# An attention, MoE and mixing chain on one core: head 0 split on three engines, its sums scanned in place, second weights loaded in sixteen parts, and second products ahead of the first at superblock 1

## The chip, the core and the metric

The kernel runs on one core of a Trainium2 chip. Its engines are TensorE (PE, with its weight loads PEld), VectorE (DVE), ScalarE (ACT), GpSimd (POOL) and SyncE (SP), which issues all DMAs. The metric is device time in microseconds (us), from the start of an execution to its end.

## The reference

Three stages follow each other: causal attention over 32 heads (4 batches of 8) of 576 rows and 64 columns with a bias from running sums, an MLP with layer norm, and an MLP after a low-rank mixing of the tokens.

```python
scores = scale * np.matmul(q, k.transpose(0, 1, 3, 2))
s_pos = np.maximum(s, 0.0)
cum = np.cumsum(s_pos, axis=-1)
bias = -(cum[:, :, :, None] - cum[:, :, None, :])
scores = np.where(causal, -1000000000.0, scores + np.minimum(bias, 0.0))
attn = softmax(scores); x = attn @ v                      # 32 heads, 576 x 64
x = x + np.maximum(layer_norm(x, g_ln) @ w_ch1, 0.0) @ w_ch2      # 2304 x 512, hidden 2048
u = x + ((x.transpose(0, 2, 1) @ U) @ V).transpose(0, 2, 1)       # rank 32
out = u + np.maximum(u @ w_ch1b, 0.0) @ w_ch2b
```

## The kernel before

Each engine has its own instruction list written by hand, and semaphores tie them together; there is no scheduler. Every fp32 operand of a product is split in a high part (rounded) and a low part (the remainder), and a product is three matmuls.

**Heads.** Head u uses buffer p = u % 2. SP loads q and k (`load_qk`), values (`load_v`) and the running sums of the head, broadcast to 128 partitions (`load_sums`, tile `cum_b`). The sums of all 32 heads come first: DVE clamps and scales `s_rows` (L1044), scans it to `cum` (L1047), SP stores that to DRAM and loads it back broadcast. POOL splits q and k (`split_scores`: L529 the high parts, L531 the low part of q, L533 the low part of k) and the values (`split_values`, L521 and L523), one head after another, two heads ahead of PE. PE's `scores` waits for `qk_lo_done`, DVE adds the sums and takes the row's least value (`bias_and_max`, L1059), ACT takes the exponential, PE transposes (L624), ACT and DVE split the transposed tile (L870, L1066), PE multiplies with the values (L645 to L647). A head has five query tiles, i = 0 to 4. SP's list for a head is: sums of u + 2, q and k of u + 3, values of u + 1, the store of u - 1; each waits for what frees its buffer. `load_v(u)` waits for `v_split`, POOL's split of the head before.

**Second weights.** `w2_f` (2048 x 512, 4 MB) is loaded by `load_second` in four parts of 1 MB, two behind head 0's list and two behind head 1's. POOL rounds and subtracts it in sixteen parts during the heads (L511, L516).

**MLPs.** 2304 tokens are worked in ten superblocks of 2 or 4 tiles of 128 rows (`NT`), each with eight groups g (`QN` = 8) of 256 hidden columns. A superblock with 2 tiles is plain (`up_plain`); one with 4 uses seven block products (`up_first`, `up_second`) and sums of weight blocks that POOL forms two groups ahead (`sums`, L548 to L555). Group 8 is the first of superblock 1, and the first with the seven-product form. The second products of a group (`down`, L754 to L756) run one group later; in a formed group they stand between the two halves: `up_first(g)`, `down(g-1, 0)`, `up_second(g)`, `down(g-1, 1)`. The inputs of superblock 1 are split by ACT (L947, L950) and DVE (`z_low`, L1166 and L1170) during group 7. DVE's list in a formed group is: L1251, L1254, L1256, the low parts of the next group's weights (L1141, L1142), the extra work of `prepare` (at group 8 `add_residual`, L1192), L1269, L1272, L1273, L1275, L1145, L1146, and the late part of `prepare` (a second `add_residual` at group 8). POOL splits the mixing matrices U and V at g == QN (L585 to L591); PE first needs them in group 9 (`mix_tokens`).

Of the kernel before, what the change touches and what calls it, by code (L numbers as in the profile page):

```python
# [5 lines left out]
F32 = mybir.dt.float32  # L6
# [92 lines left out]
def chain_kernel(nc, q, k, v, s, g_ln, wa1, wa2, U, V, wb1, wb2, out):  # L99
    ctx = ExitStack()  # L100
    with ctx:
# [45 lines left out]
        start = ExitStack()  # L147
        with start:
            s_rows = sbuf("s_rows", [HEADS, S], F32, start)
            ones = sbuf("ones", [HEADS, S], F32, start)  # L150
            cum = sbuf("cum", [HEADS, S], F32, start)
            mask = sbuf("mask", [P, P], F32, start)
        with ExitStack() as alias:
# [69 lines left out]
        ident_set, ident_done, mask_done = sem("ident_set"), sem("ident_done"), sem("mask_done")  # L223
        const_b_done, pads_done, ones_done = sem("const_b_done"), sem("pads_done"), sem("ones_done")
        s_loaded, s_pos_done, cum_done, cum_stored = sem("s_loaded"), sem("s_pos_done"), sem("cum_done"), sem("cum_stored")
        qk_loaded, v_loaded = [sem(f"qk_loaded{p}") for p in range(2)], sem("v_loaded")
        c_loaded = [sem(f"c_loaded{p}") for p in range(2)]
        x_stored = sem("x_stored")
# [13 lines left out]
        w2a_loaded = [sem(f"w2a_loaded{c}") for c in range(JC // KC)]  # L242
# [85 lines left out]

        @block.sync
        def _(sp):  # L330
            sp.dma_start(s_rows[:], s.rearrange("b h s -> (b h) s")).then_inc(s_loaded, 16)

            def whole_tiles(flat, u):
                return flat[bass.ds(u * S, FULL), :].rearrange("(t p) d -> p t d", p=P)

# [6 lines left out]
            def load_qk(u, p):  # L342

                waits_apart(sp, (qk_lo_done, 2 * (u - 1)))
                for a, src in enumerate((q, k)):
                    sp.dma_start(qk_raws[p][:, a], src[bass.ds(u, 1)].rearrange("a p s -> (a p) s")).then_inc(qk_loaded[p], 16)

# [75 lines left out]
                sp.dma_start(tiles_of(u_dram, TILE0[n] + 2 * half, 2), x_in[:]).then_inc(u_stored, 16)  # L423

            load_qk(0, 0)
            load_qk(1, 1)

            sp.wait_ge(cum_done, 1)
            sp.dma_start(cum_dram, cum[:]).then_inc(cum_stored, 16)
            sp.wait_ge(cum_stored, 16)  # L430
            for p in range(2):
                load_sums(p, p)

            sp.wait_ge(pads_done, 1)
            load_v(0)
            load_qk(2, 0)
            sp.dma_start(gain[:], g_ln.rearrange("(a n) -> a n", a=1).partition_broadcast(P)).then_inc(gain_loaded, 16)

            def load_second(j):
                sp.dma_start(w2_f[:, j:j + KC], wa2[j * P:(j + KC) * P, :].rearrange("(j p) n -> p j n", p=P)).then_inc(w2a_loaded[j // KC], 16)  # L440

            head_alone(0, 0, first=True)
            load_second(0)
            load_second(KC)
            head_alone(0, 1)
            load_second(2 * KC)
            load_second(3 * KC)
            with sp.Fori(1, LAST_M - 1) as m:
                head_alone(m, 0)
                head_alone(m, 1)  # L450
            head_alone(LAST_M - 1, 0)
            load_input(0, 0)
            load_raw(0)
            head_alone(LAST_M - 1, 1)
            load_raw(1)
            head_alone(LAST_M, 0)
            head_alone(LAST_M, 1)
# [37 lines left out]
        def _(pool):  # L495
# [11 lines left out]

            def round_second(j):

                waits_apart(pool, (w2a_loaded[j // KC], 16))  # L510
# [14 lines left out]
            def split_scores(u):  # L525

                p = u % 2
                waits_apart(pool, (qk_loaded[p], 32 * (u // 2) + 32), (scores_done, QT * (u - 1)))
                pool.tensor_scalar(qk_his[p][:, :, 0:S], qk_raws[p][:], 1.0, 1.0, ALU.mult, ALU.mult).then_inc(qk_hi_done, 1)  # L529
                pool.wait_ge(qk_hi_done, u + 1)  # L530
                pool.tensor_tensor(qk_his[p][D:P, 0, 0:S], qk_raws[p][D:P, 0], qk_his[p][D:P, 0, 0:S].bitcast(F32), ALU.subtract).then_inc(qk_lo_done, 1)  # L531
                pool.wait_ge(qk_lo_done, 2 * u + 1)
                pool.tensor_tensor(k_los[p][:], qk_raws[p][:, 1], qk_his[p][:, 1, 0:S].bitcast(F32), ALU.subtract).then_inc(qk_lo_done, 1)  # L533
# [41 lines left out]
            for g in range(NG):  # L575
# [3 lines left out]
                if g == 0:  # L579
                    pool.wait_ge(y1_done, 1)  # L580
                    pool.memset(u_raw[:], 0.0).then_inc(pad_zeroed, 1)
                    pool.memset(v_pad[:], 0.0).then_inc(pad_zeroed, 1)
                if g == QN:
                    pool.wait_ge(u_loaded, 4 * 16)
                    pool.tensor_tensor(u_pad[:, :, 0], u_raw[:], one[:].unsqueeze(2).to_broadcast([P, PT, 2 * RANK]), ALU.mult).then_inc(u_hi_done, 1)  # L585
                    pool.wait_ge(u_hi_done, 1)
                    pool.tensor_tensor(u_pad[:, :, 1], u_raw[:], u_pad[:, :, 0].bitcast(F32), ALU.subtract).then_inc(u_split, 1)
                    pool.wait_ge(v_pad_loaded, 4 * 16)
                    pool.tensor_tensor(v_hi[:], v_pad[:], one[:].to_broadcast([P, 2 * S]), ALU.mult).then_inc(v_pad_hi_done, 1)
                    pool.wait_ge(v_pad_hi_done, 1)  # L590
                    pool.tensor_tensor(v_lo[:], v_pad[:], v_hi[:].bitcast(F32), ALU.subtract).then_inc(v_pad_split, 1)  # L591
# [4 lines left out]
        def _(pe):  # L596
# [236 lines left out]
            times_values(*LAST_HEAD, 0)  # L833
            times_values(*LAST_HEAD, 1)
            for g in range(NG):
                if form(g):
                    up_first(g)
                    down(g - 1, 0)
                    up_second(g)
                    down(g - 1, 1)  # L840
                else:
                    up_plain(g)
                    if g > 0:
                        down(g - 1, 0)
                        down(g - 1, 1)
# [7 lines left out]
        def _(act):  # L853
# [174 lines left out]
        def _(dve):  # L1028
# [11 lines left out]
            dve.wait_ge(pads_done, 1)  # L1040
            nc.vector.memset(v2[:, :, 0, D:D + 1].bitcast(F32), 1.0).then_inc(ones_done, 1)
            nc.vector.memset(sum_eps[D:D + 1], 1.0e-9).then_inc(eps_set, 1)
            dve.wait_ge(s_loaded, 16)
            nc.vector.tensor_scalar(s_rows[:], s_rows[:], 0.0, UNSCALE, ALU.max, ALU.mult).then_inc(s_pos_done, 1)  # L1044
            dve.wait_ge(s_pos_done, 1)

            nc.vector.tensor_tensor_scan(cum[:], ones[:], s_rows[:], 0.0, ALU.mult, ALU.add).then_inc(cum_done, 1)  # L1047

            def bias_and_max(m, p, i):

# [1 line left out]
                w = width(i)  # L1052
                to, least = prob_of(i)
                if i == 0:
                    dve.wait_ge(c_loaded[p], 16 * (m + 1))
# [253 lines left out]
```

## Time and profile before

| | |
|---|---|
| median of 3 runs | 1063.88 us (1060.95 to 1065.18) |
| the profiled execution | 1060.33 us, its span 1058.5 us |
| mean granted TensorE clock | 0.994 |
| PE busy | 1031.0 us (97%) |
| DVE, ACT, POOL busy | 730.9, 497.4, 449.0 us (69%, 47%, 42%) |
| DMA | 122.90 MB, 116 GB/s over the span |

The span is what the profiler recorded from the first to the last instruction; 1.8 us of the execution lie around it. PE's busy share is modelled for pipelined matmuls, so where time is lost is read from the gaps before PE's instructions and from the granted clock, not from the share.

### The profile page before, as it was taken

To read this page: it belongs to the slowest core of one execution; us is meant where nothing else is said; L and a number is where in the kernel's file an instruction comes from. 1 tells how busy PE (TensorE), PEld (TensorE's weight loads), DVE (VectorE), ACT (ScalarE), POOL (GpSimd) and SP (SyncE) were. 2 spreads that over 40 slices of the span, in tenths; PEclk is the share of its full clock that TensorE was granted. 3 is DMA by queue.
4 is the path that set the end of the run, shared out by engine and by line. 5 is a ranking of instruction groups with operands and counts; after the bars stand their busy time and mean duration, and the time that the engine had idled before them with its cause. 6 is when DMAs were issued, how large, how long until landed. Compare 5 with 4: busy or idle time off the path is not lost.

```text
span 1058.5 us, 19764 instructions
## 1 busy us (share of the span) xinstructions
PE 1031.0 (97%) x6776; PEld 903.4 (85%) x6776; DVE 730.9 (69%) x1513; ACT 497.4 (47%) x977; POOL 449.0 (42%) x473
## 2 busy tenths in 40 slices
PE   6899999999899999999999999999999999999998
PEld 5688888878789888988998898889889888898987
DVE  5677777784785787687678668857656765866543
ACT  5688888873433453444444336435233333432321
POOL 7799999961363324243232233233322243323000
PEclk9999999999999999999999999999999999999999
DMA  7766666645223132212312532432331332132141
GB/s 234 252 180 176 173 176 173 175 135 155 93 78 101 40 111 90 80 61 80 120 60 80 189 110 100 127 123 70 100 120 62 118 102 98 61 109 91 61 139 40
DMA packets 117860, 122.90 MB, mean 116 GB/s; under 512 B 44000, under 2 KB 84960, under 8 KB 117792
## 3 DMA queue, kind: packets, MB, share of 16 engines
q1 hardware_dynamic: 117792, 121.99, 37.4%
q8 instruction: 43, 0.70, 0.3%
q14 instruction: 25, 0.20, 0.1%
HBM read 103.01 MB, written 18.95 MB: 115 GB/s over the span
## 4 chain that ended last, share of the span: by engine, by line
PE 91%; DVE 4%; DMA 2%; ACT 1%; issue 1%; POOL 1%; SPq 0%; DVEq 0%; POOLq 0%; ACTq 0%
PE ps_up L708 10%; PE ps_up L709 10%; PE ps_up L710 10%; PE ps_acc L755 7%; PE ps_acc L754 7%; PE ps_acc L756 7%; PE ps_s L755 5%; PE ps_s L754 5%; PE ps_s L756 5%; PE ps_s L613 4%; PE ps_up L624 3%; PE ps_x L647 2%; PE ps_x L646 2%; PE ps_x L645 2%; PE ps_up L691 2%; PE ps_acc L613 2%
## 5 line engine op out<-in xcount | busy, mean ns | idle before, releaser
L708 PE MATMUL ps_up<-z,w 128*128 128x256 f32 x896 | 255.9, 286 | 4.6 <-DVE z L1166 3.7
L709 PE MATMUL ps_up<-z,w 128*128 128x256 f32 x896 | 254.6, 284 | 0.0
L710 PE MATMUL ps_up<-z,w 128*128 128x256 f32 x896 | 254.5, 284 | 0.0
L548 POOL TENSOR_TENSOR w_f<-raw 128x256 f32<-128x256 f32 x64 | 68.8, 1074 | 410.3 <-DMA raw<-in_moe_w_ch 410.3
L708 PEld LDWEIGHTS ps_up<-z,w 128*128 128x128 f32 x896 | 172.6, 193 | 10.5 <-DVE z L1166 4.1
L709 PEld LDWEIGHTS ps_up<-z,w 128*128 128x128 f32 x896 | 172.7, 193 | 5.1
L710 PEld LDWEIGHTS ps_up<-z,w 128*128 128x128 f32 x896 | 173.0, 193 | 0.0
L754 PE MATMUL ps_acc<-w_hi,h 128*128 128x512 f32 x320 | 126.7, 396 | 1.9 <-DVE x_res L1192 1.9
L755 PE MATMUL ps_acc<-w_lo,h 128*128 128x512 f32 x320 | 126.9, 396 | 0.0
L756 PE MATMUL ps_acc<-w_hi,h 128*128 128x512 f32 x320 | 126.4, 395 | 0.0
L1022 ACT ACTIVATE h<-cs 128x768 fp32r<-128x768 f32 x64 | 54.1, 846 | 126.0 <-DVE cs L1273 126.0
L865 ACT ACTIVATE prob<-prob,neg_max 128x128 f32<-128x128 f32 (+4 forms) x160 | 96.4, 604 | 29.8 <-DVE neg_max L1059 23.6
L1275 DVE SCALAR_TENSOR_TENSOR h<-cs,h 128x768 fp32r<-128x768 f32 x64 | 67.1, 1049 | 58.3 <-ACT h L1022 58.3
L1020 ACT ACTIVATE h<-ps_up 128x256 fp32r<-128x256 f32 x64 | 24.5, 383 | 171.4 <-PE ps_up L710 171.4
L755 PE MATMUL ps_s<-w_lo,h 128*128 128x512 f32 x256 | 101.4, 396 | 0.0
L754 PE MATMUL ps_s<-w_hi,h 128*128 128x512 f32 x256 | 101.3, 396 | 0.0
L756 PE MATMUL ps_s<-w_hi,h 128*128 128x512 f32 x256 | 101.0, 394 | 0.0
L1059 DVE CUSTOM_DVE_ANT_0 prob<-ps_s,cum_b 128x128 f32<-128x128 f32 (+3 forms) x128 | 62.4, 488 | 38.5 <-PE ps_s L615 34.2
L1010 ACT ACTIVATE sp<-ps_up 128x256 f32<-128x256 f32 x64 | 24.5, 383 | 115.7 <-PE ps_up L710 115.3
L756 PEld LDWEIGHTS ps_acc<-w_hi,h 128*128 128x128 f32 x320 | 59.9, 187 | 14.5
L754 PEld LDWEIGHTS ps_acc<-w_hi,h 128*128 128x128 f32 x320 | 60.4, 189 | 13.6 <-DVE x_res L1192 2.3
L755 PEld LDWEIGHTS ps_acc<-w_lo,h 128*128 128x128 f32 x320 | 60.5, 189 | 10.6
(162 smaller groups left out, 2480.4 us busy)
## 6 DMA issues: line engine op xcount, KB each, us to landing
raw<-in_moe_w_ch SPq DMA_DIRECT2D x80, 512.0 KB, 3.6
qk_raw<-in_q SPq DMA_DIRECT2D x32, 288.0 KB, 3.9
qk_raw<-in_k SPq DMA_DIRECT2D x32, 288.0 KB, 4.4
cum_b<-cum_dram SPq DMA_DIRECT2D x32, 288.0 KB, 4.1
x_in<-x_dram SPq DMA_DIRECT2D x18, 512.0 KB, 4.1
u_dram<-x_in SPq DMA_DIRECT2D x9, 512.0 KB, 2.8
v_raw<-in_v SPq DMA_DIRECT2D x32, 128.0 KB, 3.2
w_f<-in_moe_w_ch SPq DMA_DIRECT2D x4, 1024.0 KB, 8.1
```

The costliest lines, as they stand in the source:

```text
L548: pool.tensor_tensor(to[:, I5, 1], a21, a22, ALU.add).then_inc(s1_done, 1)
L613: last = nc.tensor.matmul(bank, q2[:, i * P:(i + 1) * P], kk[:, lo:hi], start=(n == 0), stop=(n == 1 and not diag))
L708: nc.tensor.matmul(bank, w_hi, z_hi, start=(start and c == 0), stop=False, skip_group_check=True)
L709: nc.tensor.matmul(bank, w_hi, z_lo, start=False, stop=False, skip_group_check=True)
L710: last = nc.tensor.matmul(bank, w_lo, z_hi, start=False, stop=(stop and c == 1), skip_group_check=True)
L754: nc.tensor.matmul(acc[t], h_hi, w2_hi[:, j], start=(j == 0), stop=False)
L755: nc.tensor.matmul(acc[t], h_hi, w2_lo[:, j], start=False, stop=False)
L756: last = nc.tensor.matmul(acc[t], h_lo, w2_hi[:, j], start=False, stop=(j == JC - 1))
L865: nc.scalar.activation(at[:, 0:w], at[:, 0:w], ACT.Exp, bias=least, scale=-1.0).then_inc(exp_done, 1)
L1022: nc.scalar.activation(h[:, g % 2, 0, HT:4 * HT], cs[:], ACT.Relu).then_inc(hy_hi_done, 1)
L1059: nc.vector.tensor_tensor_reduce(out=like(to[:, 0:w]), in0=scored, in1=like(cum_b[p][:, 0:w]), scale=-SCALE, scalar=3.0e38, op0=ALU.add, o ...
L1275: nc.vector.scalar_tensor_tensor(out=h_lo[:, HT:4 * HT], in0=cs[:], scalar=0.0, in1=h_hi[:, HT:4 * HT].bitcast(F32), op0=ALU.max, op1=ALU. ...
```

## The change

Head 0's inputs are first in SP's list. The sums of heads 0 and 1 no longer come by way of DRAM: SP broadcasts rows 0 and 1 of s straight into `cum_b`, and DVE clamps and scans them there (`own_sums`). Head 0's split goes to ACT (high parts), DVE (low part of q) and POOL (low part of k). The second weights come in sixteen parts of 256 KB, spread over the heads, and SP's loop over heads is written out. At group 8 the second products of group 7 stand ahead of the first ones. POOL splits U and V at g == 5.

```diff
-            ones = sbuf("ones", [HEADS, S], F32, start)
+            ones = sbuf("ones", [P, S], F32, start)
...
-            sp.dma_start(s_rows[:], s.rearrange("b h s -> (b h) s")).then_inc(s_loaded, 16)
+            s_flat = s.rearrange("b h s -> (b h) s")
...
+                if isinstance(u, int) and u == 2:
+                    sp.wait_ge(q_first_done, 1)
...
             load_qk(0, 0)
+            sp.dma_start(cum_b[0][:], s_flat[0:1, :].partition_broadcast(P)).then_inc(c_loaded[0], 16)
+            sp.dma_start(s_rows[:], s_flat).then_inc(s_loaded, 16)
             load_qk(1, 1)
-
+            sp.dma_start(cum_b[1][:], s_flat[1:2, :].partition_broadcast(P)).then_inc(c_loaded[1], 16)
+
+            sp.wait_ge(pads_done, 1)
+            load_v(0)
             sp.wait_ge(cum_done, 1)
             sp.dma_start(cum_dram, cum[:]).then_inc(cum_stored, 16)
+            load_qk(2, 0)
             sp.wait_ge(cum_stored, 16)
-            for p in range(2):
-                load_sums(p, p)
-
-            sp.wait_ge(pads_done, 1)
-            load_v(0)
-            load_qk(2, 0)
...
-                sp.dma_start(w2_f[:, j:j + KC], wa2[j * P:(j + KC) * P, :].rearrange("(j p) n -> p j n", p=P)).then_inc(w2a_loaded[j // KC], 16)
...
+                sp.dma_start(w2_f[:, j], wa2[j * P:(j + 1) * P, :]).then_inc(w2a_loaded[j], 16)
+
+            for u in range(HEADS):
+                head_alone(u // 2, u % 2, first=(u == 0))
+                if u < 2:
+                    load_second(u)
+                if u % 2 == 0 and u // 2 + 2 < JC:
+                    load_second(u // 2 + 2)
...
@@ gpsimd, split_scores @@
+                if u == 0:
+                    waits_apart(pool, (qk_hi_done, 1))
+                    pool.tensor_tensor(k_los[0][:], qk_raws[0][:, 1], qk_his[0][:, 1, 0:S].bitcast(F32), ALU.subtract).then_inc(qk_lo_done, 2)
+                    return
...
-                if g == QN:
+                if g == 5:
                     pool.wait_ge(u_loaded, 4 * 16)
...
@@ tensor @@
+                    if isinstance(u, int) and u == 0:
+                        pe.wait_ge(q_first_done, 1)
                     pe.wait_ge(qk_lo_done, 2 * u + 2)
...
-                if form(g):
+                if g == QN:
+                    down(g - 1, 0)
+                    down(g - 1, 1)
+                    up_first(g)
+                    up_second(g)
+                elif form(g):
...
@@ scalar @@
+            act.wait_ge(qk_loaded[0], 32)
+            nc.scalar.activation(qk_his[0][:, :, 0:S], qk_raws[0][:], ACT.Copy).then_inc(qk_hi_done, 1)
...
@@ vector @@
+            def own_sums(u):
+
+                dve.wait_ge(c_loaded[u], 16)
+                nc.vector.tensor_scalar(cum_b[u][:], cum_b[u][:], 0.0, UNSCALE, ALU.max, ALU.mult).then_inc(own_pos_done, 1)
+                dve.wait_ge(own_pos_done, u + 1)
+                nc.vector.tensor_tensor_scan(cum_b[u][:], ones[:], cum_b[u][:], 0.0, ALU.mult, ALU.add).then_inc(own_sums_done, 1)
+
+            own_sums(0)
+            dve.wait_ge(qk_hi_done, 1)
+            nc.vector.tensor_tensor(qk_his[0][D:P, 0, 0:S], qk_raws[0][D:P, 0], qk_his[0][D:P, 0, 0:S].bitcast(F32), ALU.subtract)\
+                .then_inc(q_first_done, 1)
             dve.wait_ge(s_loaded, 16)
...
             for i in range(2):
                 bias_and_max(0, 0, i)
+            own_sums(1)
             attention(dve, head_alone)
```

DVE's list at the start, from its last small memset to the third tile of head 0, before; `s_rows` and `cum` hold all heads' inputs and sums, and the L1059 rows are `bias_and_max`:

```order
L1042 MEMSET sum_eps 1x1
L1044 TENSOR_SCALAR s_rows<-s_rows 32x576
L1047 SCALAR_TENSOR_TENSOR cum<-ones,s_rows 32x576
L1059 ISA prob_0,neg_max<-ps_s,cum_b 128x128
L1059 ISA neg_max 128x1
L1059 ISA prob,neg_max<-ps_s,cum_b 128x256
L1059 ISA neg_max 128x1
L1059 ISA prob_0,neg_max<-ps_s,cum_b 128x384
```

The same stretch of the change, where L1056 and L1058 are `own_sums`, L1062 is the low part of head 0's q, and `bias_and_max` is L1083:

```order
L1052 MEMSET sum_eps 1x1
L1056 TENSOR_SCALAR cum_b<-cum_b 128x576
L1058 SCALAR_TENSOR_TENSOR cum_b<-ones,cum_b 128x576
L1062 TENSOR_TENSOR qk_hi<-qk_raw,qk_hi 64x576
L1065 TENSOR_SCALAR s_rows<-s_rows 32x576
L1068 SCALAR_TENSOR_TENSOR cum<-ones,s_rows 32x576
L1083 ISA prob_0,neg_max<-ps_s,cum_b 128x128
L1083 ISA neg_max 128x1
L1083 ISA prob,neg_max<-ps_s,cum_b 128x256
L1083 ISA neg_max 128x1
L1056 TENSOR_SCALAR cum_b<-cum_b 128x576
L1058 SCALAR_TENSOR_TENSOR cum_b<-ones,cum_b 128x576
```

Ahead of head 0's first tile DVE now has five passes where it had two, and two more stand between its second and third tile.

POOL's list between the `sums` of group 10 and those of group 11, before; L585 to L591 split U (`u_raw`) and V (`v_pad`):

```order
L555 TENSOR_TENSOR w_f<-raw,w_f 128x256
L585 TENSOR_TENSOR u_pad<-u_raw,one 128x9x64
L587 TENSOR_TENSOR u_pad<-u_raw,u_pad 128x9x64
L589 TENSOR_TENSOR v_hi<-v_pad,one 128x1152
L591 TENSOR_TENSOR v_lo<-v_pad,v_hi 128x1152
L548 TENSOR_TENSOR w_f<-raw 128x256
```

The place in the change where the same four (L586 to L592 there) stand, ahead of the `sums` of group 8:

```order
L539 TENSOR_TENSOR rstd<-var_eps,neg_half 128x2 x2
L586 TENSOR_TENSOR u_pad<-u_raw,one 128x9x64
L588 TENSOR_TENSOR u_pad<-u_raw,u_pad 128x9x64
L590 TENSOR_TENSOR v_hi<-v_pad,one 128x1152
L592 TENSOR_TENSOR v_lo<-v_pad,v_hi 128x1152
L549 TENSOR_TENSOR w_f<-raw 128x256
```

They moved from behind three formed groups' sums to ahead of the first.

## Rows read from the trace of the kernel before

**Rows 1.** Busy time by stretch: length, engines' busy us, granted clock, DMA share, GB/s.

```profile
3.50:5.00 1.50, 0.00 (x0) 0.00 (x0) 0.98 (x1) 0.00 (x0) 0.00 (x0) 1.00 1.04 407
...
50.30:220.00 169.70, 169.70 (x1390) 139.81 (x1390) 132.36 (x431) 136.81 (x303) 157.02 (x153) 1.00 0.67 179
285.00:292.00 7.00, 3.32 (x16) 3.32 (x16) 6.23 (x6) 3.01 (x6) 1.40 (x2) 0.76 0.17 48
```

**Rows 2.** Chain of work, start of the span: start us, us, what.

```profile
0.75 0.40 SPq L331
...
1.66 3.34 DMA qk_raw<-in_k
```

**Rows 3.** Timeline of the start: start us, us, engine, line, operation.

```profile
2.65 0.45 DVE L1044 TENSOR_SCALAR s_rows<-s_rows 32x576 f32<-32x576 f32 x1 [0.45 <-DMA s_rows<-in_s]
3.13 1.35 DVE L1047 TENSOR_TENSOR_SCAN cum<-ones,s_rows 32x576 f32<-32x576 f32 x1
...
5.25 1.15 POOL L529 TENSOR_SCALAR qk_hi<-qk_raw 128x1152 fp32r<-128x1152 f32 x1 [3.31 <-DMA qk_raw<-in_k]
...
7.96 1.40 POOL L533 TENSOR_TENSOR k_lo<-qk_raw,qk_hi 128x576 fp32r<-128x576 f32 x1
...
9.50 0.45 PE L613 MATMUL ps_s<-qk_hi 128*128 128x128 f32 x1 [9.50 <-POOL k_lo L533]
...
12.08 0.56 DVE L1059 CUSTOM_DVE_ANT_0 prob<-ps_s,cum_b 128x384 f32<-128x384 f32 x1 [0.54 <-PE ps_s L615]
...
14.55 0.85 PE L624 MATMUL ps_pt<-ident_f,prob 128*128 128x128 f32 x3
```

**Rows 4.** Groups of ACT by form: busy us, mean ns of one.

```profile
L917 ACT ACTIVATE w<-raw 128x1024 fp32r<-128x1024 f32 x16 | 16.8, 1051 | 0.0
```

**Rows 5.** Two DVE lines by themselves: ns min/median/max, first and last start.

```profile
L1142 DVE TENSOR_TENSOR w<-raw,w x64: 414/419/964, 284.9 to 986.0; 128x256 fp32r<-128x256 f32 x64
...
L1146 DVE TENSOR_TENSOR w<-raw,w x64: 676/684/2591, 288.9 to 992.2; 128x512 fp32r<-128x512 f32 x64
```

**Rows 6.** DVE's timeline, groups 8 and 9.

```profile
289.49 1.75 DVE L1170 TENSOR_TENSOR z<-zf,z 128x1536 fp32r<-128x1536 f32 x1
...
295.06 0.96 DVE L1142 TENSOR_TENSOR w<-raw,w 128x256 fp32r<-128x256 f32 x1
...
301.09 2.59 DVE L1146 TENSOR_TENSOR w<-raw,w 128x512 fp32r<-128x512 f32 x1
```

**Rows 7.** POOL's timeline, the same groups.

```profile
294.28 1.46 POOL L549 TENSOR_TENSOR w_f<-raw 128x256 f32<-128x256 f32 x1
...
300.85 2.28 POOL L589 TENSOR_TENSOR v_hi<-v_pad,one 128x1152 fp32r<-128x1152 f32 x1
```

**Rows 8.** PE's timeline in the heads: first transpose of heads 2, 3 and 5.

```profile
24.76 0.28 PE L624 MATMUL ps_up<-ident_f,prob 128*128 128x128 f32 x1
...
31.49 0.28 PE L624 MATMUL ps_pt<-ident_f,prob 128*128 128x128 f32 x1
...
50.28 0.28 PE L624 MATMUL ps_pt<-ident_f,prob 128*128 128x128 f32 x1
```

**Rows 9.** POOL's timeline in head 2: split of its values.

```profile
31.34 0.46 POOL L521 TENSOR_SCALAR v<-v_raw 128x320 fp32r<-128x320 f32 x1 [3.94 <-DMA v_raw<-in_v]
```

**Rows 10.** PE's timeline, groups 8 to 10.

```profile
288.68 0.58 PE L708 MATMUL ps_up<-z,w 128*128 128x256 f32 x1 [3.68 <-DVE z L1166]
...
304.34 0.50 PE L754 MATMUL ps_acc<-w_hi,h 128*128 128x512 f32 x1 [1.87 <-DVE x_res L1192]
...
313.23 0.28 PE L708 MATMUL ps_up<-z,w 128*128 128x256 f32 x1
...
316.09 0.40 PE L754 MATMUL ps_acc<-w_hi,h 128*128 128x512 f32 x1
...
318.89 0.28 PE L708 MATMUL ps_up<-z,w 128*128 128x256 f32 x1
```

**Rows 11.** DVE's timeline in group 5: low part of a plain group's weights.

```profile
271.02 1.23 DVE L1135 TENSOR_TENSOR w<-raw,w 128x1024 fp32r<-128x1024 f32 x1 [0.53 <-ACT w L917]
```

More of the change, by code:

```diff
@@ L225, in chain_kernel @@
         s_loaded, s_pos_done, cum_done, cum_stored = sem("s_loaded"), sem("s_pos_done"), sem("cum_done"), sem("cum_stored")
+        own_pos_done, own_sums_done, q_first_done = sem("own_pos_done"), sem("own_sums_done"), sem("q_first_done")
         qk_loaded, v_loaded = [sem(f"qk_loaded{p}") for p in range(2)], sem("v_loaded")
@@ L241, in chain_kernel @@
         w1_hi_b_done, w1_lo_b_done = sem("w1_hi_b_done"), sem("w1_lo_b_done")
-        w2a_loaded = [sem(f"w2a_loaded{c}") for c in range(JC // KC)]
+        w2a_loaded = [sem(f"w2a_loaded{j}") for j in range(JC)]
         w2a_hi_done, w2a_lo_done = sem("w2a_hi_done"), sem("w2a_lo_done")
@@ L425, in _ @@
             load_qk(0, 0)
+            sp.dma_start(cum_b[0][:], s_flat[0:1, :].partition_broadcast(P)).then_inc(c_loaded[0], 16)
+            sp.dma_start(s_rows[:], s_flat).then_inc(s_loaded, 16)
             load_qk(1, 1)
+            sp.dma_start(cum_b[1][:], s_flat[1:2, :].partition_broadcast(P)).then_inc(c_loaded[1], 16)
+            sp.wait_ge(pads_done, 1)
+            load_v(0)
             sp.wait_ge(cum_done, 1)
             sp.dma_start(cum_dram, cum[:]).then_inc(cum_stored, 16)
+            load_qk(2, 0)
             sp.wait_ge(cum_stored, 16)
-            for p in range(2):
-                load_sums(p, p)
-            sp.wait_ge(pads_done, 1)
-            load_v(0)
-            load_qk(2, 0)
             sp.dma_start(gain[:], g_ln.rearrange("(a n) -> a n", a=1).partition_broadcast(P)).then_inc(gain_loaded, 16)
             def load_second(j):
-                sp.dma_start(w2_f[:, j:j + KC], wa2[j * P:(j + KC) * P, :].rearrange("(j p) n -> p j n", p=P)).then_inc(w2a_loaded[j // KC], 16)
[L442 to L457, printed above, removed]
+                sp.dma_start(w2_f[:, j], wa2[j * P:(j + 1) * P, :]).then_inc(w2a_loaded[j], 16)
[5 more added lines that the diff above has]
+                    load_second(u // 2 + 2)
+                if u == HEADS - 4:
+                    load_input(0, 0)
+                    load_raw(0)
+                if u == HEADS - 3:
+                    load_raw(1)
             for g in range(NG):
@@ L508, in round_second @@
             def round_second(j):
-                waits_apart(pool, (w2a_loaded[j // KC], 16))
+                waits_apart(pool, (w2a_loaded[j], 16))
                 pool.tensor_scalar(w2_hi[:, j], w2_f[:, j], 1.0, 1.0, ALU.mult, ALU.mult).then_inc(w2a_hi_done, 1)
@@ L1045, in _ @@
             dve.wait_ge(s_pos_done, 1)
-            nc.vector.tensor_tensor_scan(cum[:], ones[:], s_rows[:], 0.0, ALU.mult, ALU.add).then_inc(cum_done, 1)
+            nc.vector.tensor_tensor_scan(cum[:], ones[0:HEADS, :], s_rows[:], 0.0, ALU.mult, ALU.add).then_inc(cum_done, 1)
             def bias_and_max(m, p, i):
@@ L1054, in bias_and_max @@
                 if i == 0:
-                    dve.wait_ge(c_loaded[p], 16 * (m + 1))
+                    if isinstance(u, int) and u < 2:
+                        dve.wait_ge(own_sums_done, u + 1)
+                    else:
+                        dve.wait_ge(c_loaded[p], 16 * (m + 1))
                 waits_apart(dve, (scores_done, QT * u + i + 1), (pt_done, QT * (u - 1) + i + 1))
```

## The prediction

> **What bounds the kernel now.** I read three things: the busy time by stretch, to find where PE is not full or its clock is low; the timelines of PE and of what releases it in those stretches; and single instructions of DVE and POOL against their own shortest cases.
>
> From 50.3 to 220 us PE has no idle time [rows 1]. There a head costs what PE needs: 31.49 - 24.76 = 6.73 us from first transpose to first transpose [rows 8]. So a delay before or within the first heads moves everything behind it, unless PE was about to wait anyway. The change touches three stretches in which PE does lose time:
>
> 1. The start. PE's first matmul is at 9.50, released by POOL's low part of k [rows 3].
> 2. Heads 3 and 4. From 31.49 to 50.28 PE does two heads in 18.79 us; at 6.73 each it would be 13.46. That is 5.33 us lost [rows 8].
> 3. Groups 8 and 9. PE waits 3.68 us for `z_low` and 1.87 us for `add_residual` [rows 10], and between 285 and 292 its clock averages 0.76 of full, so part of that stretch is at the lower of its two levels, 1.2 GHz [rows 1]. From the beginning of the first wait (288.68 - 3.68 = 285.0) to group 10 (313.23) pass 28.2 us.
>
> **A lock between DVE and POOL.** The start of the change puts DVE and POOL to work at one time, so I look first at what that costs in this trace. POOL's L549 runs from 294.28 for 1.46 us, to 295.74 [rows 7]. DVE's L1142 starts at 295.06, takes 0.96 and ends at 296.02 [rows 6]; its shortest case is 0.414 [rows 5]. It looks as if it stood until L549 was done and then ran 0.3. L1146 does the same behind L589: POOL ends at 303.13, DVE at 303.68, after 2.59 us instead of 0.676 [rows 5 to 7]. Both DVE instructions have two operands in SBUF. I read this as one instruction of the two engines at a time, in turns. The passes of the change with two SBUF operands (the scans with `ones`, and the low part of q) should stand in that queue.
>
> The two scalings have one SBUF operand, and no row shows such a case. But 576 columns in 0.45 us [rows 3] is about 1.3 columns per ns, against 512 in 0.676, or 0.76, for L1146 [rows 5]. An instruction that moves columns at nearly twice the pace probably uses two ports as well. I count the scalings as locked, and keep the other case as a bound.
>
> The Trainium skill (SBUF — State Buffer, section "Who interferes with whom") says that a DVE instruction with two SBUF inputs, and also `tensor_scalar` in a two-port mode, shuts GpSimd out of a shared port pair for the whole instruction, and the reverse. It speaks against this change; by that rule the scalings are locked, which is my sum below, and with the scalings free the sum of the start would be 1.3 instead of 3.9.
>
> **The start, step by step.** Head 0's k lands at 1.66 + 3.34 = 5.00 now [rows 2]. Without the issue of `s_rows` ahead (0.40 us [rows 2]) it lands at 4.60. ACT starts 0.25 later, as POOL does now (5.25), and needs about 1.15 (1.051 us for 1024 columns [rows 4], here 1152): the high parts are ready at 6.0. The broadcast of row 0 stands behind k with 288 KB; at 407 GB/s [rows 1] that is 0.7 us, so it lands at 5.3. DVE scales it from 5.35 to 5.8 and scans it to 7.2 (0.45 and 1.35 [rows 3]). POOL's low part of k is ready to start at 6.05 and stands until 7.2; at 1.40 [rows 3] it ends at 8.6. DVE's low part of q (0.72, from 0.676 for 512 columns) ends at 9.3. So PE starts at 9.4, against 9.50: three engines gain next to nothing.
>
> DVE then has the scaling and scan of all sums, and POOL the split of head 1: high parts to 10.4, scaling to 10.85, low part of q to 12.2, scan to 13.5. Now come the first two tiles of `bias_and_max`, to 14.3. POOL's low part of k runs to 14.9, the scaling of row 1 to 15.3, POOL's values to 15.75, the scan to 17.05. The third tile of `bias_and_max`, at 12.08 now [rows 3], starts at 17.1. Its 0.56 + 0.1 and the exponential (0.6, an estimate from ACT's pace in [rows 4] and a fixed 0.2) release PE's three transposes near 18.45; now they are at 14.55 [rows 3]. **The start costs 3.9 us.** Queued behind: SP's store of the sums and its load of head 2 (which now waits for `cum_done`, 13.5, so head 2 lands near 18; PE wants it in head 1, at about 25), and in DVE's own list everything of head 0.
>
> Bounds: with no lock at all, PE starts at 8.05, the third tile at 12.7, the transposes at 14.1, a gain of 0.45. With the scalings free the third tile is at 14.45 and the transposes at 15.8, a cost of 1.3. If the broadcast lands 0.3 us later, POOL's 1.4 us goes ahead of the scan and the cost is 5.4. An idle PE may also keep the low clock longer; that can add 1.
>
> **Second weights in parts.** At head 2 POOL waits 3.94 us for values [rows 9], which were issued among four loads of 1 MB; the split of the next heads and the store of x follow late, and PE loses the 5.33 us. In the change 512 KB stand behind head 0's list, 256 KB behind heads 1, 2 and every second one after. The DMA engines' mean share in the steady heads is 0.67 [rows 1], so a third of 6.73, 2.2 us a head, is free; 256 KB at 407 GB/s is 0.65 us. I see no backlog. What is late next is POOL: it is busy 157.0 of 169.7 us in the steady heads [rows 1], so 0.5 us a head is free. Heads 2 and 3 carry two passes over the weights each where the others carry one, about 1 us more. POOL works two heads ahead, so I let that give back only 0.2. **Gain 5.1 us**, between 0 (the waits come back with another cause) and 5.3. The written-out loop costs nothing: SP is not waited for in the steady heads.
>
> **U and V split at g == 5.** POOL's four passes begin at about 269.4, when POOL is idle. DVE's L1135 at 271.02 [rows 11] would stand about 1.0 us behind the second of them; PE has eight transposes to do in that time. I count 0.15.
>
> **Second products first at group 8.** Pace at full clock: 24 first products from 313.23 to 316.09, 2.86; 12 second products to 318.89, 2.80 [rows 10]. From 285.0 the twelve second products of group 7 run to 287.8, and `up_first(8)` begins when `z_low` is done, 288.85 with the shift: a wait of 1.0 instead of 3.68, and the clock should stay up. It ends at 291.7. `up_second(8)` now follows at once and waits for L1251, which stands behind L1170 on DVE (289.49 + 1.75 + 0.42 [rows 6], so 291.8 with the shift): 0.1 to 0.2 and another 0.1 for L1256; it ends at 294.15. Here the missing cover shows: `up_first(9)` waits for L1269, and between lie L1141, L1142, `add_residual` and L1269 itself, 1.0 + 0.41 + 0.68 + 0.41 from 292.7, so 295.25, a wait of 1.1. It runs to 298.1, `down(8, 0)` to 300.9. The second `add_residual` is done near 299.6, since L1145 and L1146 no longer stand behind POOL's split of U and V (2.59 us for one [rows 6]), so the wait of 1.87 goes. Then 2.15, 2.8 and the mixing: group 10 begins near 306.9, not 313.23. That is 6.3; I leave 0.3 for hand-offs that I count as free. **Gain 6.0 us** with the 0.15 in it. If one stretch at the low clock stays it is 4.4, with both 2.6.
>
> **Sum.** 3.9 - 5.1 - 6.0 = -7.2 us. From the profiled execution, 1060.33, that is 1053.1. The median of the runs shown, 1063.88, is 3.55 above it, so I forecast 1063.9 - 7.2 = **1056.7 us** for the median after.
>
> **Rivals.**
> - *No lock that matters at the start.* For it: no row has a scan or a scaling beside POOL. Against: L1142 and L1146. Sum -0.45 - 5.1 - 6.0 = -11.5: 1052.4.
> - *The lock in the worse order, or a long low clock.* The broadcast lands after ACT is done; the margin is only 0.2 us. Start 5.4 to 6.4: sum about -5, 1059.
> - *The stalls of heads 3 and 4 come back.* SP's order, not the megabytes, made the values late, since each load of values waits for POOL's split before. Against: the steady heads have the same order and no waits. Sum 3.9 - 0.3 - 6.0 = -2.4: 1061.5.
> - *Slower: every part of the weights costs.* If a part goes at the 179 GB/s mean of the steady heads [rows 1] it takes 1.5 us of queue, ahead of the next sums, q, k and values. Twelve parts lie in heads 4 to 26. POOL's 0.5 us a head hides 1.0 for a pair of heads; if the loads behind come 2.2 us late, each part costs 1.2, so 14 in all: 1063.9 - 7.2 + 14 = 1071. It decides above 1.05 us per part. Against: the free third of the DMA time.
>
> **How the numbers follow.** 0.5% (5.3 us) is about what a measurement of this kernel can tell. My forecast has a chance of 0.5, with its own range 1054 to 1060 (the scalings free at one end, one stretch of low clock at the other); two thirds of it lie beyond 5.3. No lock: 0.2, all faster. Worse order: 0.15, a quarter faster. Stalls back: 0.1, same. Parts cost: 0.05, slower. Faster: 0.33 + 0.2 + 0.04, with a little for the two rivals, 0.58; same 0.37; slower 0.05. The range reaches from the no-lock case to the returned stalls: 1051.5 to 1062.
>
> **What would show it.** Start: the first scan at 5.8 at its 1.35 us, POOL's low part of k over 2 us long, PE's first matmul at 9.2 to 9.6, the third tile of `bias_and_max` near 17. If POOL's passes keep 1.40 beside the scans, the lock is wrong and the gain is larger. Heads: first transposes 6.7 apart from head 2 to 5, and no wait of PE for L1066. Group 8: one wait of about 1 us before the first products of group 8, one of 1.1 before those of group 9, none at `add_residual`. I am wrong if PE waits for weights or values in heads 4 to 30, or if PE's clock falls again between 285 and 310.

## The result, and the profile after

| | before | after |
|---|---|---|
| median | 1063.88 us (1060.95 to 1069.33, 9 runs) | 1057.60 us (1055.33 to 1060.66, 9 runs) |
| profiled execution | 1060.33 us, span 1058.5 | 1055.69 us, span 1053.9 |
| mean granted clock of the span | 0.994 | 1.000 |

The ratio is 0.9939, with a 95% interval of 0.992 to 0.9958. The change makes the kernel 0.6% faster. The median was forecast at 1056.7, 0.9 us from what was measured.

**The start** of the changed kernel, from the timeline of all engines (it answers to [rows 3]):

```profile
5.93 1.40 POOL L527 TENSOR_TENSOR k_lo<-qk_raw,qk_hi 128x576 fp32r<-128x576 f32 x1 [3.99 <-ACT qk_hi L869]
6.75 0.90 DVE L1056 TENSOR_SCALAR cum_b<-cum_b 128x576 f32<-128x576 f32 x1 [4.55 <-DMA cum_b<-in_s]
7.68 1.36 DVE L1058 TENSOR_TENSOR_SCAN cum_b<-ones,cum_b 128x576 f32<-128x576 f32 x1
...
9.07 1.52 DVE L1062 TENSOR_TENSOR qk_hi<-qk_raw,qk_hi 64x576 fp32r<-64x576 f32 x1
10.07 1.79 POOL L532 TENSOR_TENSOR qk_hi<-qk_raw,qk_hi 64x576 fp32r<-64x576 f32 x1
10.62 1.55 DVE L1065 TENSOR_SCALAR s_rows<-s_rows 32x576 f32<-32x576 f32 x1
10.84 0.45 PE L616 MATMUL ps_s<-qk_hi 128*128 128x128 f32 x1 [10.84 <-DVE qk_hi L1062]
...
11.93 1.49 POOL L534 TENSOR_TENSOR k_lo<-qk_raw,qk_hi 128x576 fp32r<-128x576 f32 x1
12.20 2.43 DVE L1068 TENSOR_TENSOR_SCAN cum<-ones,s_rows 32x576 f32<-32x576 f32 x1
13.39 1.50 POOL L518 TENSOR_SCALAR v<-v_raw 128x320 fp32r<-128x320 f32 x1
...
17.55 0.53 DVE L1083 CUSTOM_DVE_ANT_0 prob<-ps_s,cum_b 128x384 f32<-128x384 f32 x1
...
18.89 0.75 PE L627 MATMUL ps_pt<-ident_f,prob 128*128 128x128 f32 x3
```

Read the ends, not the starts. POOL's L532 ends at 11.86 and DVE's scaling at 12.17; POOL's L534 at 13.42 and DVE's scan at 14.63; POOL's L518 starts at 13.39 and ends at 14.89, just behind that scan. The two engines take turns, one instruction each. The scan of all sums takes 2.43 us where the same scan took 1.35 with POOL idle, the scaling 1.55 where it took 0.45 [rows 3]. The third tile starts at 17.55 and the three transposes at 18.89, against 14.55: 4.34 us lost.

That is one profile. Edits 5, 6, 9 and 10 below leave the start as it is here, and head 1's first transpose is at 22.92, 21.77, 21.80 and 23.19 us in theirs, against 22.29 here and 18.04 before: 3.7 to 5.2 us late, as the turns fall (DVE's low part of q takes 0.76 us in 6 and 9, 1.59 and 1.72 in 5 and 10).

**The heads**: PE's timeline, first transposes of heads 2, 3 and 5 (they answer to [rows 8]), then POOL's, splits of values (to [rows 9]).

```profile
29.18 0.28 PE L627 MATMUL ps_up<-ident_f,prob 128*128 128x128 f32 x1
...
35.90 0.28 PE L627 MATMUL ps_pt<-ident_f,prob 128*128 128x128 f32 x1
...
49.82 0.28 PE L627 MATMUL ps_pt<-ident_f,prob 128*128 128x128 f32 x1
```

```profile
26.54 0.46 POOL L518 TENSOR_SCALAR v<-v_raw 128x320 fp32r<-128x320 f32 x1 [3.61 <-DMA v_raw<-in_v]
...
33.46 0.46 POOL L518 TENSOR_SCALAR v<-v_raw 128x320 fp32r<-128x320 f32 x1 [1.36 <-DMA v_raw<-in_v]
```

The waits of PE that are left there, from its timeline:

```profile
46.70 0.32 PE L616 MATMUL ps_s<-qk_hi 128*128 128x128 f32 x1 [0.20 <-POOL k_lo L534]
...
54.23 0.32 PE L616 MATMUL ps_s<-qk_hi 128*128 128x128 f32 x1 [0.40 <-POOL k_lo L534]
```

Heads 3 and 4 take 13.92 us where they took 18.79, so 4.87 of the 5.33 are gone. Part of these was the clock: from 40 to 50 us 0.83 of the full clock was granted before, and 1.00 is now. The next head takes 7.53 (its successor's transpose is at 57.35), 0.8 more than 6.73. POOL still waits for values, in heads 1 and 2, but PE no longer does; what it waits for, before the products of heads 5 and 6, is POOL's `k_lo`. At head 6 PE is 0.33 us behind the kernel before; the change has given back in the heads what the start cost, 4.0 of 4.34.

**Groups 8 and 9**: windows (to [rows 1]) and PE's timeline (to [rows 10]).

```profile
285.00:292.00 7.00, 6.00 (x37) 5.00 (x35) 6.89 (x7) 4.12 (x7) 1.72 (x2) 1.00 0.10 32
292.00:313.20 21.20, 19.99 (x127) 17.78 (x126) 18.62 (x35) 9.54 (x20) 7.96 (x10) 1.00 0.27 89
```

```profile
289.01 0.39 PE L711 MATMUL ps_up<-z,w 128*128 128x256 f32 x1 [1.00 <-DVE z L1190]
...
295.89 0.35 PE L711 MATMUL ps_up<-z,w 128*128 128x256 f32 x1 [1.07 <-DVE h L1294]
...
306.59 1.09 PE L779 MATMUL ps_pt<-y_first,u_pad 128*128 128x512 f32 x4
307.52 0.28 PE L711 MATMUL ps_up<-z,w 128*128 128x256 f32 x1
```

Two waits of 1.0 us, none for `add_residual`, and the full clock. Group 6's second products end at 285.04, where PE goes on to those of group 7; in the kernel before they ended at 285.0 and the wait of 3.68 began. From there to group 10 pass 22.5 us where 28.2 passed [rows 10]: 5.75 us gained.

Behind it one us is lost again. In the middle of superblock 3 PE waits 1.86 us for `h`:

```profile
497.56 0.36 PE L711 MATMUL ps_up<-z,w 128*128 128x256 f32 x1 [1.86 <-DVE h L1294]
```

At that place it waited 0.89 us before:

```profile
502.28 0.36 PE L708 MATMUL ps_up<-z,w 128*128 128x256 f32 x1 [0.89 <-DVE h L1269]
```

Nothing of the change is there. DVE and POOL take turns just ahead of it (POOL's L550 takes 1.46, DVE's L1166 0.96 at 490.8); that another turn made the wait longer is my reading, which no run tested. The sum: +4.34 - 4.0 - 5.75 + 1.0 = -4.4, and the spans differ by 4.6.

### The profile page after: what moved, and what is told of

The parts are those of the page before. It is cut to its first block, busy times and chain, and to the rows that moved or that the text cites. A ratio compares the mean times of both kernels' runs of the same rounds, so it can differ in the third digit from the quotient of the medians.

```text
span 1053.9 us, 19319 instructions
## 1 busy us (share of the span) xinstructions
PE 1027.2 (97%) x6776; PEld 899.6 (85%) x6776; DVE 740.4 (70%) x1518; ACT 498.1 (47%) x978; POOL 446.3 (42%) x471
## 4 chain that ended last, share of the span: by engine, by line
PE 90%; DVE 4%; POOL 2%; DMA 1%; issue 1%; ACT 1%; SPq 0%; POOLq 0%; DVEq 0%; ACTq 0%
PE ps_up L711 10%; PE ps_up L712 10%; PE ps_up L713 10%; PE ps_acc L758 7%; PE ps_acc L757 7%; PE ps_acc L759 7%; PE ps_s L758 6%; PE ps_s L757 5%; PE ps_s L759 5%; PE ps_s L616 4%; PE ps_up L627 3%; PE ps_x L650 2%; PE ps_x L649 2%; PE ps_x L648 2%; PE ps_up L694 2%; PE ps_acc L616 1%
## 5 line engine op out<-in xcount | busy, mean ns | idle before, releaser
L549 POOL TENSOR_TENSOR w_f<-raw 128x256 f32<-128x256 f32 x64 | 64.2, 1003 | 407.0 <-DMA raw<-in_moe_w_ch 407.0
L1083 DVE CUSTOM_DVE_ANT_0 prob<-ps_s,cum_b 128x128 f32<-128x128 f32 (+3 forms) x128 | 62.2, 488 | 29.3 <-PE ps_s L618 27.7
```

The costliest lines, as they stand in the source:

```text
L549: pool.tensor_tensor(to[:, I5, 1], a21, a22, ALU.add).then_inc(s1_done, 1)
L1083: nc.vector.tensor_tensor_reduce(out=like(to[:, 0:w]), in0=scored, in1=like(cum_b[p][:, 0:w]), scale=-SCALE, scalar=3.0e38, op0=ALU.add, o ...
```

## The experiments

Each kernel is the changed one with one edit. All were timed in five rounds. The number behind a ratio is its 95% interval.

**1. The start of before, all else of the change.** SP's first loads, the sums and the split of head 0 as in the kernel before.

```diff
-            own_sums(0)
             dve.wait_ge(qk_hi_done, 1)
-            nc.vector.tensor_tensor(qk_his[0][D:P, 0, 0:S], ...)
-            own_sums(1)
```

> Start of the kernel before (POOL alone splits head 0, all sums by way of DRAM), everything else as in the change. If DVE and POOL shut each other out in the change's start, this takes back its 4.3 us: the first transpose of head 1 is near 18.0 us instead of 22.3, and the time is 10 to 11 us below the kernel before (ratio 0.990), 4 us below the change. If the start of the change costs nothing beyond a shift that later waits absorb, it stays at the change's time (6 us below before, ratio 0.994). If the split on three engines helps, it is slower than the change.

Measured: 1053.87 us, 0.9901 [0.9881, 0.9921]. Head 1's first transpose is at 19.12, where the changed kernel has it at 22.29. I had expected 18.0; edit 7, with the same start, has 17.94, so one start can differ by a us from profile to profile. By the medians the start of the change costs about 3.7 us; without it the change is worth 1%.

**2. The split alone.** Head 0's split stays on three engines, all sums go by way of DRAM as before, with `s_rows` first in SP's list again.

```diff
-            own_sums(0)
-            own_sums(1)
+            (load_sums(p, p) behind cum_stored, as before)
```

> The change with head 0 split on three engines, but all sums by way of DRAM as before, so that DVE's scaling and scan of s_rows are done before POOL has anything to do. If the scans are what the lock makes dear, the split alone is free or gains a little: PE's first matmul near 8.6 us, but the first bias_and_max waits for the broadcast from DRAM near 10.4 us as before, so within 1 us of the kernel with the old start (ratio 0.989 to 0.991). If the split itself costs, it is 2 us or more slower than that.

Measured: 1052.79 us, 0.9892 [0.986, 0.9923]. Its PE timeline:

```profile
8.37 0.44 PE L617 MATMUL ps_s<-qk_hi 128*128 128x128 f32 x1 [8.37 <-POOL k_lo L528]
...
11.30 0.69 PE L617 MATMUL ps_s<-qk_hi 128*128 128x384 f32 x1 [1.47 <-DVE neg_max L1073]
```

The split brings PE's first matmul from 9.50 to 8.37; then PE waits 1.47 us for the first sums. So the split by itself costs nothing that these runs can tell, and the whole cost comes with the scans in place.

**3. Only head 0's sums in place.** Head 1's come by way of DRAM.

```diff
-            sp.dma_start(cum_b[1][:], s_flat[1:2, :]...)
+            load_sums(1, 1)                      # behind cum_stored
-            own_sums(1)
```

> The change, but only head 0's sums are scanned in place; head 1's come by way of DRAM. DVE loses a scaling and a scan between the second and the third tile of head 0 (2.5 us with what they wait for). If DVE's list is the chain of the start, this is 2 to 2.5 us faster than the change (ratio 0.992) and the first transpose of head 1 is near 20 us. If only PE's late first matmul counts, no difference to the change.

Measured: 1059.51 us, 0.9958 [0.9933, 0.9983], not sooner than the change; 1.9 us later by the medians, but the intervals overlap. Head 1's first transpose is at 24.28, 2.0 later. The scan that was taken out came back as a wait; from the timeline of all engines:

```profile
16.91 0.33 SPq L359 DMA_DIRECT2D cum_b<-cum_dram  x1
...
22.81 0.29 DVE L1083 CUSTOM_DVE_ANT_0 prob<-ps_s,cum_b 128x128 f32<-128x128 f32 x1 [2.26 <-DMA cum_b<-cum_dram]
...
23.16 0.44 PE L616 MATMUL ps_s<-qk_hi 128*128 128x384 f32 x1 [1.77 <-DVE neg_max L1083]
```

The sums can be stored only when DVE has scanned them, at 15.1 here (its scan again took 2.44 us), and SP issues the load at 16.91 behind the store and head 2's q and k. The locked DVE list is late for both ways.

**4. The lock by itself.** POOL starts on head 1 only when DVE's scans are done.

```diff
+            split_scores(0)
+            pool.wait_ge(own_sums_done, 2)
+            split_scores(1)
```

> As the change, but POOL begins the split of head 1 only when DVE has both sums of its own, so the two engines do not run two-operand passes side by side after 9 us. If the lock costs the time, DVE's low part of q takes 0.7 (not 1.52), the scaling of all sums 0.45 (not 1.55), the scaling of row 1 0.45 (not 1.15), the scan of all sums 1.35 (not 2.43), and the third tile of bias_and_max is at 14.4, not 17.55. POOL's split of head 1 then ends near 17.5 and its values near 18.5, so PE waits about 1 us for k_lo of head 1 and the first transpose of head 1 comes near 20.3 (22.29 in the change): 1055.6 us. Rival, DVE's list itself is too long, lock or not: the rows keep their length, the third tile stays at 17.5, the split of head 1 comes after it and PE waits longer: head 1 at 26 and 1061.

Measured: 1059.74 us, 0.9961 [0.9942, 0.9979]. DVE's timeline (lines are one higher here):

```profile
8.87 0.76 DVE L1063 TENSOR_TENSOR qk_hi<-qk_raw,qk_hi 64x576 fp32r<-64x576 f32 x1
9.65 0.45 DVE L1066 TENSOR_SCALAR s_rows<-s_rows 32x576 f32<-32x576 f32 x1
10.14 1.35 DVE L1069 TENSOR_TENSOR_SCAN cum<-ones,s_rows 32x576 f32<-32x576 f32 x1
...
11.95 0.44 DVE L1057 TENSOR_SCALAR cum_b<-cum_b 128x576 f32<-128x576 f32 x1
...
13.70 0.53 DVE L1084 CUSTOM_DVE_ANT_0 prob<-ps_s,cum_b 128x384 f32<-128x384 f32 x1
```

0.76, 0.45 and 1.35 us instead of 1.52, 1.55 and 2.43: with POOL quiet, every pass has its own length, the scaling too. That settles the lock, and that the scalings are in it. The third tile is 3.85 us earlier than in the change; 1.0 of it is not the lock's, since the first sums landed sooner in this run (DVE began on them at 5.76, not 6.75). The Trainium skill (SBUF — State Buffer, section "Who interferes with whom") says this of DVE's two-input passes and of `tensor_scalar` in a two-port mode against GpSimd; the trace agrees, 1.55 against 0.45 us for the scaling, and shows it for the scan as well, 2.43 against 1.35. In which mode the scaling ran no row says.

The time I had expected, 1055.6, did not come. PE waits where it was expected to, 1.83 us for `k_lo` of head 1, but its clock then falls; PE's row and the window behind it:

```profile
18.17 0.33 PE L617 MATMUL ps_s<-qk_hi 128*128 128x128 f32 x1 [1.83 <-POOL k_lo L534]
```

```profile
20.00:26.00 6.00, 6.00 (x23) 4.27 (x23) 3.69 (x11) 3.63 (x9) 3.44 (x3) 0.50 0.59 191
```

A granted clock of 0.50 is the lower level, 1.2 GHz. Head 1 takes 8.76 us from transpose (22.04) to transpose (30.80) instead of 6.73, so the wait costs 2.0 more than itself in that head. By head 6 this kernel is only 0.98 us behind the change (58.33 against 57.35); the rest of the 2.9 us between the two profiles lies behind the heads, where the clock from 220 to 252 us is 0.89 here and 1.00 in the change. Work that leaves the lock comes out later, on POOL.

**5. Four loads of 1 MB again.** As in the kernel before, two behind each of the first two heads.

```diff
-                if u % 2 == 0 and u // 2 + 2 < JC:
-                    load_second(u // 2 + 2)
+                if u < 2: load_second(2 * u * KC); load_second((2 * u + 1) * KC)
```

> The change, but the second weights come again in four loads of 1 MB behind heads 0 and 1. If the megabytes are what made the values late, heads 3 and 4 lose about 5 us again where the change loses 1.4: 3 to 5 us slower than the change, ratio to before 0.997 to 0.999, and waits of more than 3 us for values on POOL in head 2. If SP's order made them late, no difference to the change.

Measured: 1061.49 us, 0.9981 [0.9964, 0.9997], 3.9 us above the change. First POOL's timeline, then PE's:

```profile
35.83 0.46 POOL L517 TENSOR_SCALAR v<-v_raw 128x320 fp32r<-128x320 f32 x1 [3.71 <-DMA v_raw<-in_v]
```

```profile
46.22 0.25 PE L647 MATMUL ps_x<-pt_hi,v 128*66 128x64 f32 x1 [1.31 <-POOL v L519]
...
53.57 0.28 PE L626 MATMUL ps_pt<-ident_f,prob 128*128 128x128 f32 x1
```

The values are late again, and head 5's first transpose is at 53.57 instead of 49.82, 3.75 us. The megabytes in the queue made the stalls, not SP's order; whether by the size of a load or by their place behind the first two heads, the edit does not separate.

**6. The passes over the weights moved.** No head has two of them; the last two parts are split while POOL waits in the last head. The loads of the parts move with the passes.

```diff
-                if u in (2, 3):
-                    round_second(u - 2)
-                    second_remainder(u - 2)
...
-                        round_second(u // 2)
+                        round_second(u // 2 - 2)
```

> The change, but no two passes over the second weights in heads 2 and 3: part j is loaded and split two heads pairs later, and the last two parts are split while POOL waits for the last values. If POOL's load is what costs 1.4 us in heads 2 to 5, that goes: 1 to 1.4 us faster than the change (ratio 0.9925 to 0.993), first transposes 6.73 apart from head 1 on. If the late loads cost it, POOL still waits over 3 us for the values of head 1 and the 1.4 us stay.

Measured: 1057.38 us, 0.9933 [0.9909, 0.9956]: no gain. In the heads it does what was expected: first transposes at 21.77, 28.49, 35.22, 41.95, 48.68, 55.41, all 6.73 apart, and head 6 is 1.94 us ahead of the change. Of that, 0.52 is there at head 1 already, from other turns at the start; 1.42 come in the heads. POOL waits for values as before, so late values are not what cost this time:

```profile
25.68 0.46 POOL L518 TENSOR_SCALAR v<-v_raw 128x320 fp32r<-128x320 f32 x1 [3.34 <-DMA v_raw<-in_v]
...
32.47 0.46 POOL L518 TENSOR_SCALAR v<-v_raw 128x320 fp32r<-128x320 f32 x1 [1.24 <-DMA v_raw<-in_v]
```

In this profile the gain goes between the heads and the first groups. Windows of 220 to 252 us, first of this kernel, then of the next one, which has the same passes:

```profile
220.00:252.00 32.00, 27.48 (x178) 23.25 (x177) 19.59 (x43) 15.25 (x30) 12.44 (x14) 0.84 0.23 70
```

```profile
220.00:252.00 32.00, 27.43 (x197) 23.72 (x197) 20.34 (x40) 15.84 (x31) 9.97 (x10) 1.00 0.34 100
```

PE is busy as long and waits as long (2.37 us at the last place, in both), but the clock was 0.84. From the last head's transposes (229.20) to group 8 (291.18) pass 61.98 us; in the next kernel, 225.52 to 283.30, 57.78. I put the 4.2 us down to this clock, since nothing else in the stretch differs by as much; why it fell here and not there no run tells. Of this kernel's nine runs one had a mean clock of 1.000 and took 1053.98; the two of the change at 1.000 took 1055.33 and 1055.69. A gain of about 1.5 us may be there when the clock stays up; single runs do not show it.

**7. Start of before and moved passes together.** Edits 1 and 6.

> The old start and the moved passes together, with the rest of the change. If both effects add: 4.3 and 1.2 us below the change, ratio 0.988 to 0.990, near 1052.5 us. If the old start leaves POOL enough room by itself, equal to the kernel with the old start alone (0.990).

Measured: 1051.98 us, 0.9891 [0.986, 0.9922]: the time that was expected, but the 1.9 us to edit 1 are inside the intervals.

**8. Split alone and moved passes together.** Edits 2 and 6.

> The split on three engines with all sums by way of DRAM, and no head with two passes over the weights. Without them the 1.4 us lost from head 3 to head 5 go: first transposes 6.73 apart from 18.7 on, and 1051.4 us against 1052.8 with the passes where the change has them. Rival, the time comes back before group 0 as a longer stretch at the low clock: 1052.8.

Measured: 1053.46 us, 0.9915 [0.9892, 0.9939], no gain over edit 2. At the end of the heads it is 1.27 us ahead (226.88 against 228.15 for the transposes of the last head's output); in superblock 3 it waits 1.86 us where edit 2 alone waits 1.00, and the clock between 400 and 500 is 0.98. So the moved passes gained in no pair that was timed more than the intervals are wide; 7, 2 and 1 cannot be told apart, and all three are below both kernels, by 3.7 us or more in the medians.

**9. The order of before at group 8.** Group 8's first products between the second products of group 7, U and V still at g == 5.

```diff
-                if g == QN:
-                    down(g - 1, 0)
-                    down(g - 1, 1)
-                    up_first(g)
-                    up_second(g)
-                elif form(g):
+                if form(g):
```

> The change, but group 8 in the order of before (first products, then second ones between the halves); U and V still split at g == 5. If the order is worth what the forecast says, the wait for z_low is 3.7 us again with a stretch at the low clock behind it, less the waits of 1.1 and 0.1 that the new order has: 3 to 4 us slower than the change (ratio 0.997). If the gain of groups 8 and 9 came from moving U and V alone, no difference.

Measured: 1059.62 us, 0.9959 [0.9946, 0.9972]. PE's timeline:

```profile
289.49 0.58 PE L711 MATMUL ps_up<-z,w 128*128 128x256 f32 x1 [3.79 <-DVE z L1185]
...
310.39 0.28 PE L711 MATMUL ps_up<-z,w 128*128 128x256 f32 x1
```

From the beginning of the wait, 285.70, to group 10 pass 24.7 us, against 22.5 in the change and 28.2 before. The order is worth 2.2 us.

**10. U and V split at g == 8 again**, the new order kept.

```diff
-                if g == 5:
+                if g == QN:
```

> The change, but U and V split at g == QN again. POOL's four passes then lie beside L1169 and L1170 of DVE, the second add_residual is late by 3 us or more, and PE waits for it in down(8): 3 to 5 us slower than the change (ratio 0.997 to 0.999). If the wait of before came from elsewhere, within 1 us of the change.

Measured: 1062.13 us, 0.9987 [0.9972, 1.0002]. PE's timeline, then DVE's, then POOL's:

```profile
308.35 0.80 PE L757 MATMUL ps_acc<-w_hi,h 128*128 128x512 f32 x1 [3.01 <-DVE x_res L1216]
...
317.13 0.28 PE L711 MATMUL ps_up<-z,w 128*128 128x256 f32 x1
```

```profile
303.54 1.64 DVE L1169 TENSOR_TENSOR w<-w_f,w 128x256 fp32r<-128x256 f32 x1
305.11 2.59 DVE L1170 TENSOR_TENSOR w<-raw,w 128x512 fp32r<-128x512 f32 x1
```

```profile
304.86 2.29 POOL L590 TENSOR_TENSOR v_hi<-v_pad,one 128x1152 fp32r<-128x1152 f32 x1
```

L1170 stands behind POOL's L590 (which ends at 307.15) for 2.59 us, the instruction and the length of [rows 6]; `add_residual` follows it and PE waits 3.01. Group 6's second products end near 289.77 here (PE's wait for `z` ends at 293.72 after 0.98, and begins 2.97 us behind that point as in the change, at 289.01 - 1.00 = 288.01 there), so 27.4 us pass to group 10. Edits 9 and 10 together say what the parts are worth:

| from the end of group 6's second products to group 10 | old order | new order |
|---|---|---|
| U and V at g == 8 | 28.2 us | 27.4 us |
| U and V at g == 5 | 24.7 us | 22.5 us |

Moving U and V is worth 3.5 to 4.9 us, the order 0.9 to 2.2; the medians of edits 10 and 9, 4.5 and 2.0 us above the change, agree. Part of it is the clock: from 285 to 320 us it is 0.90 before, 0.95 in edits 9 and 10, and 1.00 in the change. In edit 10 the wait of 3.01 us and what the lower clock took, 0.05 of 35 us or 1.75, make up 4.8 of the 4.9. The order alone would be hardly worth having: the second wait grows from 1.87 to 3.01, because PE comes to it sooner.

## Why the prediction was right, point by point

- **The start, +3.9.** Measured +4.34; the lock was right, and the size nearly. Edit 4 shows the lock, edits 1 and 2 the cost, 3.7 to 4.8 us in the medians. One step was wrong: the broadcast landed at 6.75, not 5.3, so POOL's low part of k went ahead of the scan at its 1.40, and PE started at 10.84 instead of 9.4. Three of the signs named for the start failed with it: the first scan began at 7.68 and not 5.8, POOL's low part of k was not over 2 us long (it ran ahead of the scan, not beside it), PE did not start by 9.6. The lock shows in the passes behind them. The order is that of the rival "the worse order", and yet the third tile was 0.45 late and not 1.4: POOL used the time in which DVE had nothing to do, so one pass fewer was left to take turns with. That the sum of the start came out near all the same is luck in part.
- **The second weights, -5.1.** The term was mis-sized: -4.0 measured to head 6, at a PE that had come 4.3 us later. Edit 5 shows the mechanism. The missing us is POOL's: I let the two passes over the weights in heads 2 and 3 cost 0.2, with the argument that POOL works two heads ahead. It does not yet do so there, since values still came late (waits of 3.61 and 1.36 us). Edit 6 takes those passes out, and heads 1 to 6 are 6.73 apart, with the values as late as here. The forecast's sign, heads 2 to 5 at 6.7, held up to head 4; head 4 took 7.18.
- **Group 8, -6.0.** Measured -5.75, with the waits that were forecast: 1.00 for `z`, 1.07 for `h` before group 9, none for `add_residual`, and no low clock. I had written the gain under the order, had U and V's move take away the wait of 1.87 there, and counted its new place as a cost of 0.15. Edits 9 and 10 share it out otherwise: most of it is the move of U and V, 3.5 to 4.9 us, since with the new order the wait would have been 3.01 with a lower clock behind it.
- **Sum, -7.2.** The medians give -6.3, the two profiled executions -4.6. The profile of before stands 3.55 below its median and that of after 1.9, and no row explains that difference. In the traces, from which the terms were taken, the change is worth 2.6 us less than the sum; the terms account for about as much: 0.4 at the start, 1.1 in the heads, 0.25 at group 8, and 1.0 in superblock 3, which was not foreseen. That the median came within 0.9 us of the forecast is luck in part.
- **Rivals.** No lock: refuted by edit 4. The worse order: it came, at 4.34 and not at 5.4 to 6.4. Stalls come back: no, edit 5 shows what they would have looked like. Every weight part costs: no, the steady heads keep their 6.73 us. The long low clock is not in this kernel's rows, but in those of edit 4.
- **What stays open.** What makes the wait in superblock 3 0.9 to 1.2 us in some kernels and 1.86 in others, and why the clock of 220 to 252 us differs between kernels with the same work there.

## What to carry to other kernels

Before work is moved to an idle engine, look at which pairs of engines take turns: POOL and DVE had free time one after the other but not at one time, and the scans in place on DVE, beside POOL's split of head 1, gave a start 4 us later than the trip by way of DRAM, and waiting for one another was no better (edit 4). Separate the parts of a change that lie in one stage with a table of two by two; here the part that looked like a detail (where U and V are split) carried most of it. A short wait of PE is cheap only while the clock stays up: in edit 4, 1.83 us cost 3.8, with what the lower clock took from the head behind it.

## What the hardware showed that was not expected

- **The first sums landed late.** The DMA issues of the first 8 us, with the KB of one and the median us from issue to landing:

```profile
qk_raw<-in_k SPq DMA_DIRECT2D x2, 288.0 KB, 4.3
cum_b<-in_s SPq DMA_DIRECT2D x2, 288.0 KB, 5.4
```

  As many bytes as k, spread from one row to 128 partitions, take 5.4 us, by the median of two. From 4.5 to 5.5 us the queue moved 106 to 124 GB/s where it moved 378 from 3 to 4 us. DVE begins on them at 6.75 us here, at 7.15 to 7.48 in edits 3, 5, 6, 9 and 10, and at 5.76 in edit 4. It is not the broadcast by itself: over the whole span, from the page of the changed kernel, the sums of the other heads, spread in the same way, land no later than q and k.

```profile
qk_raw<-in_q SPq DMA_DIRECT2D x32, 288.0 KB, 4.1
qk_raw<-in_k SPq DMA_DIRECT2D x32, 288.0 KB, 4.6
...
cum_b<-cum_dram SPq DMA_DIRECT2D x30, 288.0 KB, 4.1
```

  What makes it slow at the start no run separates.
- **The clock of one stretch is not settled by the work in it.** Between 220 and 252 us PE is busy 27.4 to 27.5 of 32 us in all twelve profiles. The granted clock there was 1.00 in five of them (before and after are two of these), 0.95 in four, and 0.84, 0.84 and 0.89 in three. At 0.84 it cost 4.2 us (edit 6), as much as the whole difference of many edits. The runs of one kernel differ in their mean clock too: of the nine of the change, those with a mean clock of 1.000 took 1055.33 and 1055.69 us, those with 0.993 and 0.994 took 1058.29 to 1060.66. Nor does the length of a wait settle it: PE waited 2.36 us before group 0 and 1.86 in superblock 3 of the change, with the clock at 1.00 around both, while the 1.83 us of edit 4 and the 1.86 of edit 8 were followed by the lower level. Profiles should be compared in the stretch from 220 to 252 us first.
